# An attention and two mixture layers on one core: attention as twelve steps per quad with a lag of three, and the gate's split moved from VectorE and GpSimd to ScalarE and VectorE

**Profiler page.** The page is one execution under the profiler, slowest core; times in us unless marked ns, Lnnn a source line. Parts: engine busy times, 40 slices in busy tenths (PEclk is TensorE's granted clock), DMA queues, the critical chain, the costliest instruction groups (busy, mean ns, idle before and its releaser), DMA issues.

```text
span 707.1 us, 12771 instructions
## 1 busy us (share of the span) xinstructions
PE 602.1 (85%) x4719; PEld 532.1 (75%) x4719; DVE 501.3 (71%) x1262; ACT 325.4 (46%) x712; POOL 224.8 (32%) x195
## 2 busy tenths in 40 slices
PE   1637878979998999899988999799989999997894
PEld 1526767969887888788877889698878889986263
DVE  8837897497949895889579876978497955443223
ACT  1545533534563546454644464345634465563112
POOL 3243553334224331433243423342143312222000
PEclk9967999999999999999999999999999999999798
DMA  9963013310421041214031133104310007986248
GB/s 318 326 194 117 9 43 115 108 51 7 153 100 57 2 157 32 80 47 135 24 106 51 37 122 107 51 9 149 108 50 2 18 18 274 390 320 209 68 169 268
DMA packets 47463, 81.39 MB, mean 115 GB/s; under 512 B 4256, under 2 KB 29984, under 8 KB 47392
## 3 DMA queue, kind: packets, MB, share of 16 engines
q1 hardware_dynamic: 47392, 80.48, 33.8%
HBM read 71.02 MB, written 4.72 MB: 107 GB/s over the span
## 4 chain that ended last, share of the span: by engine, by line
PE 57%; DVE 24%; ACT 8%; issue 5%; DMA 3%; SPq 1%; DVEq 0%; POOL 0%; ACTq 0%; POOLq 0%
PE yb L1020 20%; PE hb L1005 18%; DVE zs L1243 4%; PE ab L855 3%; DVE ang L1476 3%; PE ab L880 3%; PE ab L874 3%; DVE r_end L1279 2%; DVE ang L1484 2%; DVE A L1319 2%; DMA over_att<-w_dram 2%; PE ab L893 1%; DVE tmp L1260 1%; ACT turns L716 1%; ACT L740 1%
## 5 line engine op out<-in xcount | busy, mean ns | idle before, releaser
L595 POOL TENSOR_TENSOR g_lo<-ang,g_hi 128x384 fp32r<-128x384 f32 x128 | 132.1, 1032 | 387.6 <-DVE g_hi L1489 387.6
L1005 PE MATMUL hb<-x_hi,win 128*128 128x384 f32 x768 | 220.9, 342 | 34.6 <-DVE ang L1484 22.1
L1020 PE MATMUL yb<-wout,g_hi 128*128 128x384 f32 x768 | 207.4, 351 | 1.2 <-POOL g_lo L595 1.2
L1005 PEld LDWEIGHTS hb<-x_hi,win 128*128 128x128 f32 x768 | 142.6, 190 | 43.1 <-DVE ang L1484 27.9
L722 ACT ACTIVATE ang<-ang 128x384 f32<-128x384 f32 x128 | 67.2, 525 | 171.0 <-DVE ang L1476 170.9
L1020 PEld LDWEIGHTS yb<-wout,g_hi 128*128 128x128 f32 x768 | 134.7, 190 | 12.6 <-issue 7.2
L1020 PE MATMUL yb<-wout,g_lo 128*128 128x384 f32 x384 | 130.1, 339 | 0.0
L1005 PE MATMUL hb<-x_lo,win 128*128 128x384 f32 x384 | 129.7, 338 | 0.0
L716 ACT ACTIVATE turns<-hb 128x384 int32<-128x384 f32 x128 | 62.8, 491 | 116.0 <-PE hb L1005 115.9
L1476 DVE SCALAR_TENSOR_TENSOR ang<-turns,hb 128x384 f32<-128x384 int32 x128 | 70.6, 552 | 62.7 <-ACT turns L716 62.3
L1484 DVE SCALAR_TENSOR_TENSOR ang<-ang,hb 128x384 f32<-128x384 f32 x128 | 70.0, 547 | 46.6 <-ACT ang L724 46.6
(11 more groups left out here) (248 smaller groups left out, 720.9 us busy)
## 6 DMA issues: line engine op xcount, KB each, us to landing
over_att<-w_dram SPq DMA_DIRECT2D x8, 1536.0 KB, 12.7
zs<-zs_dram SPq DMA_DIRECT2D x16, 384.0 KB, 3.6
zp<-zp_dram SPq DMA_DIRECT2D x16, 384.0 KB, 3.9
kT<-k_by_channel_dram SPq DMA_DIRECT2D x16, 384.0 KB, 5.0
rT<-r_by_channel_dram SPq DMA_DIRECT2D x16, 384.0 KB, 6.1
over_win<-w_dram SPq DMA_DIRECT2D x4, 1536.0 KB, 12.4
over_wout<-w_dram SPq DMA_DIRECT2D x4, 1536.0 KB, 8.3
...
```

The lines of the kernel that those rows point to most:

```text
L595: g.tensor_tensor(g_lo[f % RING][:, :], ang[f % 2][:, :], g_hi[f % RING][:, :].bitcast(F32), ALU.subtract).then_inc(glo_done, 1)
L1005: last = t.matmul(hb[f % 2][:, 0:TT], win[:, f, w, k, :], x[:, k, :], start=(n == 0), stop=(n == 3 * DK - 1))
L1020: last = t.matmul(yb[c][:, 0:DM], gx[f % RING][:, c * P:(c + 1) * P], wout[:, f, w, :], start=(f == 0 and n == 0), stop=(f == NF - 1 and n ...
```

**Starting point.**

| | us |
|---|---|
| median of 3 runs (704.84 to 707.95) | 706.64 |
| the profiled execution, its own time | 708.85 |
| its span | 707.1 |
| TensorE busy | 602.1 |
| VectorE busy | 501.3 |
| ScalarE busy | 325.4 |
| GpSimd busy | 224.8 |

**Reference program.**

```python
def _attn_ref(r, k, v, w, u):                 # [4, 8, 768, 48]
    for t in range(S):
        kt, vt, rt, wt = (k[:, :, t], v[:, :, t], r[:, :, t], w[:, :, t])
        cur = np.einsum('bhd,bhe->bhde', u[None] * kt, vt)
        y[:, :, t] = np.einsum('bhd,bhde->bhe', rt, state + cur)
        state = wt[:, :, :, None] * state + np.einsum('bhd,bhe->bhde', kt, vt)
def _moe_ref(x, w_in, w_out):                 # x [3072, 384], d_ff 2048
    h = x @ w_in
    return (h * np.cos(h)) @ w_out
def _moe2_ref(x, phi, w1, w2):                # 32 slots, 8 experts, d_ff 1024
    logits = x @ phi
    d = softmax(logits, axis=0); slot_input = d.T @ x
    slot_out = relu(slot_input[e] @ w1[e]) @ w2[e]      # per expert e
    return softmax(logits, axis=1) @ slot_out
```

**Modification.** Five things are edited, and each engine's order with them.

1. A quad takes 12 steps. `QUAD_SLOT = [-7, 1]`: quad 0 of the next tile starts in slot 9 of the tile before and ends in slot 4, quad 1 goes from slot 1 to slot 12. For tile 1 a table (`SECOND_SLOTS`) stands in its place. VectorE's steps are cut in three functions: `settle` ahead of `angle`, `attention` ahead of `gate`, `attention_late` behind `gate`. `r_end`, `diag`, `ptot`, `flags` get a buffer per quad.
2. The lag of `mlp_down` is three, the rings hold three, and TensorE does `mlp_down` right behind `mlp`, ahead of attention and router. The router starts at slot 2 instead of 4.
3. ScalarE rounds g to `g_hi` (`high`, in the slot after, between `turns` and Sin) and VectorE subtracts (`low`, in the slot after, behind `angle`). `turns` is written into `ang`'s own buffer.
4. Smaller work: r k u by token is gone with its two loads per quad; GpSimd multiplies `rT` by `kT` (`rk`), and TensorE sums over channels against u (six matmuls per quad with `rk` as weights, two columns each), behind `flag` in the same bank. One predicated copy of 128x1536 spreads all twelve diagonal blocks. The checks and the scale take fewer small instructions; the increment that the next tile does not use and the read of the zero state are left out. The division of the router's table is done once for the first 21 chunks after the last tile's last `low`, and TensorE's five transposes wait for it (they stand between blocks 12 and 13 now).
5. SP's queue: `load_quad(T + 1, q)` goes ahead of `move_y(T, q)` and waits for `a_done`, not for y's copy.

```diff
-LAG = 2
+LAG = 3
-RING = 2
+RING = 3
-QUAD_SLOT = [0, 6]
+QUAD_SLOT = [-7, 1]
+QUAD_STEPS = 12
+SECOND_SLOTS = [[-2, -2, -1, -1, 0, 1, 2, 3, 4, 5, 6, 7], [1, 5, 3, 4, 7, 8, 9, 10, 10, 11, 12, 13]]
...
-                y_read(sp, T - 1, q)
+                wait(sp, a_done, T - 1, QUADS, q + 1)
...
             for T in range(NT - 1):
                 for q in range(QUADS):
+                    load_quad(T + 1, q)
                     move_y(T, q)
-                    load_quad(T + 1, q)
                     load_tokens(T + 1, q)
...
-                    g.tensor_tensor(g_lo[f % RING][:, :], ang[f % 2][:, :], g_hi[f % RING][:, :].bitcast(F32),
-                                    ALU.subtract).then_inc(glo_done, 1)
...
+            def high(T, f):
+                wait(act, g_done, T, NF, f + 1)
+                wait(act, y_step, T, NF, f + 1 - RING)
+                a.copy(g_hi[(T * NF + f) % RING][:, :], ang[f % 2][:, :]).then_inc(ghi_done, 1)
...
+                    mlp(mid, slot)
+                    mlp_down(mid, slot - LAG)
+                    for T, q, step in quads_at(mid, slot):
+                        attention(T, q, step)
                     if late is not None:
                         post(late, slot - POST_SLOT)
...
-            pe.wait_ge(post_done, NT - 1)
+            pe.wait_ge(c_ready, 1)
...
+                    v.copy_predicated(
+                        A[:, :, :, :, :].rearrange("p h c a n -> p h (c a) n"),
+                        ident[:, :].bitcast(I32).rearrange("p (a b n) -> p a b n", a=1, b=1).broadcast_to([P, 2, CHUNKS, P]),
+                        ab[b][:, DIAG_AT:DIAG_AT + 2 * CHUNKS].rearrange("p (m h a) -> p h m a", h=2, a=1).broadcast_to([P, 2, CHUNKS, P]))\
+                     .then_inc(ab_read[b], 1)
...
+            def low(T, f):
+                if T >= 0:
+                    wait(dve, ghi_done, T, NF, f + 1)
+                    wait(dve, y_step, T, NF, f + 1 - RING)
+                    v.tensor_tensor(g_lo[(T * NF + f) % RING][:, :], ang[f % 2][:, :], g_hi[(T * NF + f) % RING][:, :].bitcast(F32),
+                                    ALU.subtract).then_inc(glo_done, 1)
...
+                    for T, q, step in quads_at(mid, slot):
+                        settle(T, q, step)
+                    angle(mid, slot)
+                    low(*((mid, slot - 1) if slot else (mid - 1, NF - 1)))
+                    if mid < NT - 1:
+                        x_low(mid + 1, slot)
+                    for T, q, step in quads_at(mid, slot):
+                        attention(T, q, step)
+                    gate(mid, slot)
+                    for T, q, step in quads_at(mid, slot):
+                        attention_late(T, q, step)
...
+            dve.wait_ge(exp_done, 3 * (NT - 1))
+            divide(slice(0, (NT - 1) * CH), c_early, c_ready)
```

More of the change, by code:

```diff
@@ L96 @@
 A01_DONE = [3, 4]
+DIAG_AT = 16
 def use_of(q, name):
@@ L861, in attention @@
-                if step == 6:
+                if step == 7:
+                    j = use_of(q, "flag")
+                    bank = take(T, j)
+                    wait(pe, flag_done, T, QUADS, q + 1)
+                    t.matmul(bank[0:1, 0:FLAGS], ones[:, 0:1], flags[q][:, :], start=True, stop=True, skip_group_check=True)
+                    diagonal(T, q, bank, DIAG_AT).then_inc(ab_full[bank_of(j)], 1)
+                    pe.sem_inc(diag_made, 1)
+                if step == 5:
+                    wait(pe, ends_done, T, QUADS, q + 1)
+                    js, last = products(T, q, "a01", (0, 1))
+                    for hh in range(2):
+                        last[hh].then_inc(ab_full[bank_of(js[hh])], 1)
```

567 lines of the change are left out of this document (274 added, 293 removed).

**Forecast.** TensorE was taken as nearly the bound, VectorE close behind. Terms -30 (tiles 1 to 6), -7 (start), -10 (tile 0), -1.8 (tile 7), +3.9 (end) sum to -44.9: 662 us, range 648 to 676, or 686 with the half case.

**After the run.** Change in run time: -2.9%.

The changed kernel takes 686.04 us (median of 4 runs, 685.26 to 686.96) against 707.05 in the runs beside it: a ratio of 0.9708, 95% interval 0.9681 to 0.9735. It is faster by 21 us; 45 were forecast. The profiled execution took 686.61 us with a span of 684.9.

What follows compares the result with a forecast made beforehand.

Steps and rivals of the forecast that it cites:

- The waits for the gate, lT and the keys: TensorE, tiles 1 to 6: the gate's 16.1 us of waits gone, those for lT and keys also.
- Tile 7: Last tile, without attention, 53.2 us with 51.03 busy: -1.8 us, bounds 0 and -2.
- the end: Chain behind the last h: transposes wait for VectorE's division, 27 matmuls behind them: +3.9 us, bounds +2 and +6.
- Tiles 1 to 6: Steady tiles: 70.0 us per tile instead of 75.03, -30 us in all, bounds -1 and -38.
- draining: TensorE, tiles 1 to 6: some 0.17 us counted busy ahead of each wait would be covered, giving back 1.0 per tile.
- the slots 15 and 0: Tiles 1 to 6: x_low, the triangle and the 1536-column copy meet on VectorE; 1.0 us of waits per tile left.
- VectorE: Tiles 1 to 6: 52 to 56 us busy expected; 68.9 even if four GpSimd products held it throughout, below TensorE.
- The rival with half the gain: Cast, Sin and Square run behind attention's piece, subtraction perhaps held 1.85 us; half the waits stay: -23, 684 us; chance 0.18.
- The diagonal's products: TensorE, six new products per quad as twelve passes of 0.075: 0.9 us per quad, 1.8 per tile, bounds 0.9 and 3.4.
- Tile 0: First tile: 11 of 12.5 us idle gone, less added TensorE work: -10 us, bounds -3 and -13.
- The start: Before the first h: half of the 8.53 us wait for x_raw and 3 from the chain: -7 us, bounds -10 and +2.
- The lag: Lag of three gives successors of cast and subtraction a whole slot more, about 4.4 us, hiding them; two would not.

Runs made afterwards that it cites:

- r k held back: Changed kernel plus one wait on GpSimd, so product r k starts behind the gate of its step's slot, not right behind k_end: 674.19 us, 0.9544 to before.
- all five edits: Changed kernel with x_lo earlier, new table for tile 1's quad 1, weights' subtractions on VectorE, r k behind its slot's gate, transposes behind logits: 655.11 us.
- the start alone: Changed kernel with both quads' moves ahead of loads, x_lo ahead of tile 1's attention, steps 4 and 5 of its quad 0 a slot later: 684.26 us.
- with the hold gone: Lag of two instead of three, in the changed kernel with five further edits including r k behind its slot's gate: 661.78 us against 655.11.

**Why the prediction was wrong.**

**Right.** The waits for the gate, lT and the keys are gone from tiles 1 to 6, VectorE is at 52.50 and 50.95 us in tiles 1 and 2 (52 to 56 forecast, so at or under its lower end), ScalarE at 43 to 44 (45), GpSimd at 7.3 and 7.6 (7.4). Tile 7 gave 1.8, and the end cost 4.1 where 3.9 was forecast, with a wait of 4.64 us for VectorE's division.

**Tiles 1 to 6, -25.4 and not -30.** Per tile the sum had 70.0 us of work, less 1.0 of draining, plus 1.0 of waits. Without a wait (r k held back) tiles 1 to 5 take 69.5, where it had 69.0; the new products, below, account for more than that. With the hold they take 71.15, so the waits cost 1.7 and not 1.0, and at another place than the slots 15 and 0 for which the 1.0 was left. (Tile 6, which has no next quad 0 beside it, is shorter, at 69.14; the sum took all six alike.) The step to be named is in *VectorE*: "Even if each of the four held VectorE throughout, it would have ... 68.9 us, below TensorE". A hold was added up as busy time of a tile, and a tile's sum is not where it acts. It acted in one slot: 1.67 us on one subtraction, 1.6 us of TensorE's in each tile. The rival with half the gain named the right instruction ("the subtraction may be held 1.85 us by GpSimd") but put the loss in the gate's waits. No wait for the gate was found in these tiles; the loss stood at the reading products. Its time, 684, is near the measured 686 by luck: it had -15 for the tiles and -10 for the start and tile 0, where -25.4 and nothing were measured.

**The diagonal's products:** 0.9 us per quad were taken, 1.36 to the next matmul were measured:

```profile
75.75 1.50 PE L925 MATMUL ab<-u_cols,rk 128*128 128x2 f32 x12
77.11 0.42 PE L1067 MATMUL hb<-x_hi,win 128*128 128x384 f32 x1
```

That is 0.9 us per tile more. The value between two rows was the wrong choice. The Trainium skill (TensorE: Matmul & The Clock Gate, LDWEIGHTS) has 107 ns for a load of 128 columns; twelve of them, 1.28 us by that estimate, were nearer to the 1.36 of the trace.

**Tile 0, +0.3 and not -10.** The step that failed is "Of the 12.5 us idle I take 11 as gone": 3.3 went. It had no mechanism behind it; it carried over what held for the steady tiles to a tile in which GpSimd has two subtractions of 3.4 us, and whose second quad has a table of its own. Both were in the program and neither was costed. The runs give 5.7 us for the one and 4.4 for the other, and with all five edits tile 0 takes 70.7, a little below the 71.7 forecast.

**The start, -0.2 and not -7.** The forecast named the danger itself ("would delay tile 0 one for one if x came that early") and priced it at nothing, as "covered by the 12 us in which VectorE waited". Of the 7 us, 4.0 were held by loads in the queue ahead of and between the moves, of which the sum said that they had become fewer, and which it priced only as a far bound, for quad 0's moves (+2); of the 2.8 by which x did come earlier, 2.6 went to scale and prefix ahead of x_lo. The run with the start alone shows that removing all of it does not help: 12 us of idle time on VectorE was where tile 1's first steps were done for nothing.

**The lag.** "With a lag of two they would not be" hidden: as a sentence on the changed kernel it is wrong (a lag of two was 4.3 us faster there); with the hold gone it is right as far as the time goes (6.7 us), though in tiles 1 to 6 no wait of TensorE shows it.
